# Streaming the MLP matmuls' moving operand from the last column to the first

### What is the reference?

```python
def _attn_ref(q, k, v, tau):                       # 1 x 6016 x 256 each
    qn = q / (np.linalg.norm(q, axis=1, keepdims=True) + 1e-06)
    kn = k / (np.linalg.norm(k, axis=1, keepdims=True) + 1e-06)
    s = kn.transpose(0, 2, 1) @ qn / tau           # 256 x 256
    s = s - s.max(-1, keepdims=True)
    a = np.exp(s)
    a /= a.sum(-1, keepdims=True) + 1e-09
    return v @ a

def _moe_ref(x, w_in, w_out):                      # 256 -> 2048 -> 256
    h = x @ w_in
    return (h * np.cos(h)) @ w_out

def _moe2_ref(x, w_in, w_out):                     # 256 -> 2048 -> 256
    h = x @ w_in
    return (h * (1.0 / (1.0 + np.exp(-h)))) @ w_out

# result = _moe2_ref(_moe_ref(attention))
```

### What was edited?

`backwards` turns the moving operand's view around: it starts at the last token of the block and steps by minus one element. It is put on both parts of the moving operand in `hidden`, `output1` and `output2`. The output of a `hidden` matmul thus lies in reverse order of tokens in its bank, and so do `h`, `work`, `g_hi` and `g_lo`; the second GEMM reads those from last to first, and its output has the tokens in their own order again. The stationary operands, the outputs' views, the attention matmuls, the folding of the weights and all other engines' instructions are as before.

```diff
@@ -1074,6 +1074,9 @@
             @block.tensor
             def _(pe):
 
+                def backwards(moving):
+                    return moving[:, ::-1]
+
                 def three_passes(out, w_hi, w_lo, m_hi, m_lo, start, stop):
                     nc.tensor.matmul(out, w_hi, m_hi, start=start, stop=False, skip_group_check=True)
                     nc.tensor.matmul(out, w_hi, m_lo, start=False, stop=False, skip_group_check=True)
@@ -1151,7 +1154,7 @@
                         pe.wait_ge(c22_ready, q + 1)
                     for j in range(2):
                         mm = three_passes(banks[:, to, j, 0:n], wt[:, 0, w - 1, j, :], wt[:, 1, w - 1, j, :],
-                                          xf_hi[:, t % 2, x - 1, 0:n], xf_lo[:, t % 2, x - 1, 0:n],
+                                          backwards(xf_hi[:, t % 2, x - 1, 0:n]), backwards(xf_lo[:, t % 2, x - 1, 0:n]),
                                           i in (1, 5) and j == 0, True)
                     mm.then_inc(p_done[i], 1)
 
@@ -1171,7 +1174,8 @@
                             f = 2 * j + odd
                             cols = slice(d * P, (d + 1) * P)
                             mm = three_passes(banks[:, x_bank(t, d), half, 0:n], w1out[s][:, 0, f, cols],
-                                              w1out[s][:, 1, f, cols], g_hi[:, slot, j, 0:n], g_lo[:, slot, j, 0:n],
+                                              w1out[s][:, 1, f, cols], backwards(g_hi[:, slot, j, 0:n]),
+                                              backwards(g_lo[:, slot, j, 0:n]),
                                               s == 0 and g % 4 == 0 and j == 0,
                                               s == STEPS - 1 and g % 2 == 1 and j == 1)
                         if g % 4 == 3:
@@ -1205,8 +1209,8 @@
                         at, half = OUT_AT[o]
                         for j in range(2):
                             mm = three_passes(banks[:, at, half, 0:n], o2w[s][:, 0, w - 1, j, :],
-                                              o2w[s][:, 1, w - 1, j, :], g_hi[:, place, j, 0:n],
-                                              g_lo[:, place, j, 0:n], s == 0 and o in FIRST_OF_BANK and j == 0,
+                                              o2w[s][:, 1, w - 1, j, :], backwards(g_hi[:, place, j, 0:n]),
+                                              backwards(g_lo[:, place, j, 0:n]), s == 0 and o in FIRST_OF_BANK and j == 0,
                                               s == STEPS - 1 and j == 1)
                         mm.then_inc(o_done[o], 1)
```

### What does the profiler show before the change?

How to read it: one execution, slowest core, us unless ns; L and a number is a source line. 1 busy time by engine, 2 the same in 40 slices (tenths; PEclk the granted TensorE clock), 3 DMA queues, 4 the chain that set the end, 5 groups by cost and what they waited for, 6 DMA issues and landing times. The chain is left out here.

```text
span 1082.6 us, 21169 instructions
## 1 busy us (share of the span) xinstructions
PE 1041.7 (96%) x8718; PEld 1034.2 (96%) x8718; DVE 957.0 (88%) x1061; ACT 803.8 (74%) x871; POOL 0.8 (0%) x7
## 2 busy tenths in 40 slices
PE   7976899999999999999999899999999999999998
PEld 7965899999999999999999899999999999999998
DVE  7977898999999998999887389999999999999986
ACT  7757777787887877878766478877877877876764
POOL 0000000000000000000000000000000000000000
PEclk9988899999999999999999999999999999999999
DMA  8820001213123033033135510011011011001000
GB/s 287 299 65 1 20 1 60 81 47 127 32 97 127 15 113 127 1 127 115 57 116 195 235 45 10 31 41 40 1 40 40 2 40 40 16 25 35 21 21 15
DMA packets 18285, 76.03 MB, mean 70 GB/s; under 512 B 1808, under 2 KB 5904, under 8 KB 16144
## 3 DMA queue, kind: packets, MB, share of 16 engines
q1 hardware_dynamic: 18192, 74.72, 19.5%
HBM read 47.71 MB, written 27.00 MB: 69 GB/s over the span
## 5 line engine op out<-in xcount | busy, mean ns | idle before, releaser
L1078 PE MATMUL banks<-g_hi,w1out 128*128 128x256 f32 (+1 forms) x768 | 214.8, 280 | 0.0
L1079 PE MATMUL banks<-g_lo,w1out 128*128 128x256 f32 (+1 forms) x768 | 214.6, 279 | 0.0
L1080 PE MATMUL banks<-g_hi,w1out 128*128 128x256 f32 (+1 forms) x768 | 214.5, 279 | 0.0
L1078 PE MATMUL banks<-xf_hi,h1w 128*128 128x256 f32 (+1 forms) x672 | 191.3, 285 | 22.6 <-ACT banks L455 13.8
L1078 PE MATMUL banks<-g_hi,o2w 128*128 128x256 f32 (+1 forms) x672 | 187.3, 279 | 3.7 <-DVE g_lo L869 2.2
L1078 PE MATMUL banks<-xf_hi,h2w 128*128 128x256 f32 (+1 forms) x672 | 188.0, 280 | 2.3 <-ACT s_part L463 1.6
L1079 PE MATMUL banks<-xf_lo,h1w 128*128 128x256 f32 (+1 forms) x672 | 189.6, 282 | 0.0
L1080 PE MATMUL banks<-xf_hi,h1w 128*128 128x256 f32 (+1 forms) x672 | 189.5, 282 | 0.0
L1079 PE MATMUL banks<-xf_lo,h2w 128*128 128x256 f32 (+1 forms) x672 | 187.5, 279 | 0.0
L1080 PE MATMUL banks<-xf_hi,h2w 128*128 128x256 f32 (+1 forms) x672 | 187.5, 279 | 0.0
L1080 PE MATMUL banks<-g_hi,o2w 128*128 128x256 f32 (+1 forms) x672 | 186.9, 278 | 0.0
(11 more groups left out here) (119 smaller groups left out, 2320.0 us busy)
## 6 DMA issues: line engine op xcount, KB each, us to landing
w_scr<-w_split SPq DMA_DIRECT2D x8, 1792.0 KB, 9.3
qk_raw<-qk SPq DMA_DIRECT2D x23, 512.0 KB, 4.6
h2w<-w_scr SPq DMA_DIRECT2D x4, 1792.0 KB, 8.1
o2w<-w_scr SPq DMA_DIRECT2D x4, 1792.0 KB, 8.3
form<-v_tiles SPq DMA_DIRECT2D x11, 512.0 KB, 5.1
x_scr<-xo SPq DMA_DIRECT2D x11, 512.0 KB, 3.0
form<-x_scr SPq DMA_DIRECT2D x11, 512.0 KB, 4.1
y_tiles<-xo SPq DMA_DIRECT2D x11, 512.0 KB, 5.0
```

The source lines that it names most:

```text
L1078: nc.tensor.matmul(out, w_hi, m_hi, start=start, stop=False, skip_group_check=True)
L1079: nc.tensor.matmul(out, w_hi, m_lo, start=False, stop=False, skip_group_check=True)
L1080: return nc.tensor.matmul(out, w_lo, m_hi, start=False, stop=stop, skip_group_check=True)
```

### How long did it take before?

| what | value |
| --- | --- |
| time, median of 3 runs (range) | 1085.84 us (1085.13 to 1091.54) |
| span of the profiled execution | 1082.6 us |
| TensorE matmul (PE) busy | 1041.7 us, 96%, 8718 matmuls |
| TensorE weight load (PEld) busy | 1034.2 us, 96% |
| VectorE (DVE) busy | 957.0 us, 88% |
| ScalarE (ACT) busy | 803.8 us, 74% |
| mean granted TensorE clock | 0.985 |

### What did the forecast say?

The prediction took TensorE to bound the kernel where the change acts. It added 0 for 8,352 matmuls to 1,085.84 us and forecast 1,086 us, range 1,080 to 1,098 us.

### Faster or slower?

The edit cost 0.86% of the run time.

| | before | with the change |
| --- | --- | --- |
| first measurement, median of 3 | 1085.84 us | |
| measured together, median of 11 (range) | 1090.74 us (1083.55 to 1096.08) | 1100.26 us (1097.04 to 1104.51) |
| ratio, 95% interval | | 1.0086 (1.0062 to 1.011) |
| span of the profiled execution | 1082.6 us | 1102.7 us |

The change costs 0.86%, about 9.5 us between the medians. The two profiled executions differ by more, 20 us: by their spans the one before lies near the fast end of its kernel's runs and the one after is the slowest of its kernel's. A good part of the document is about why one kernel scatters so.

The account below looks back on a forecast made before the run.

Parts of the forecast that it names:

- TensorE bounds the MLPs: From 300 to 530 us TensorE is busy 227.63 of 230 us, so any change in matmul length goes straight into the span.
- Nothing else changes: No instruction, byte or wait is removed; ScalarE and VectorE work on the same slices; the second GEMM reverses the order back.
- something other than the stream sets it: In the MLPs, a 192-column matmul takes 0.11 us, more than its columns need, so the stream does not pace it.
- A reversed run has the same rate: Streamed operand of the MLP matmuls: same count of neighbouring 4-byte elements, so the same rate; plus 0 for 8,352 matmuls.
- 256-column matmuls have one pace: In the attention part a 256-column matmul lasts 0.12 us until the next start, with about 10 ns of slack.
- The price of a column: From attention matmuls of 384 and 256 columns: 128 more cost about 0.05 us, 0.4 ns each, one per cycle at 2.4 GHz.
- The prediction's own price: Over the 8,352 matmuls, every nanosecond of start-up that a reversed operand might add would be 8 us.
- The rival of one element in two cycles: Descending operand reads halve the rate: 107 ns more per 256-column matmul, 860 us in all; slower by over 1% had 0.27.
- 1,086 us, range 1,080 to 1,098: Whole kernel: forecast time and range, with chances 0.03 faster by over 1%, 0.70 within 1%, 0.27 slower by over 1%.
- the sum of 1,085.84 us: Whole kernel: the time before, 1,085.84 us, plus 0 for the 8,352 matmuls with reversed operands.

### Why was the prediction wrong?

The main cause: read downwards, the 256-column matmuls of the MLPs cannot hold the fastest pace that they have upwards, 113.3 ns from start to start. They run at 117.8 or 120.0 ns. In the two profiled executions this is 21.2 us of matmul pace, where the spans differ by 20.1 us; the medians differ by 9.5 us. In the kernel with three tiles read upwards and three downwards in turn, every long stretch at 113.3 ns lay in upward tiles, and where upward tiles turned into downward ones the pace was lost without a wait. With only the first GEMM downwards the two stood side by side, nine gaps of 113 ns and then nine of 118 ns.

- **TensorE bounds the MLPs, and what a matmul gains or loses goes into the span.** Right. Between the two profiled executions the gaps between matmuls at the full clock grew by 21.2 us, 4.7 us came from more matmuls at the half clock, and 5.8 us of waits and other long gaps went away: 20.1 us in all, the difference of the spans.
- **Nothing else changes.** Right: VectorE and ScalarE had the same instruction counts and the same busy time within 2 us, and the attention matmuls and the 192-column ones kept their pace. At 192 columns something other than the stream sets it, as the prediction said: with half of the weight's columns, and so half of the output's partitions, in two of three passes the pace there fell from 111.7 to 97.0 ns, while at 256 columns it did not move.
- **A reversed run has the same rate, since it is one run of neighbouring 4-byte elements with the same count.** This is the step that failed, the term put at 0 for 8,352 matmuls. Neighbouring elements in descending order are not read like ascending ones at 256 columns and the full clock. Groups of 4 tokens in descending order, each read upwards, showed the same gaps of 115, 118 and 120 ns as the fully reversed stream, and groups of 32 stayed at 117.8 ns too. So the order of the addresses over the stream seems to count, more than the step between neighbours; that the groups are read in two nested loops was not ruled out as their reason. The place where the stream starts is not the reason: with all blocks moved so that a downward stream started on a multiple of 64 bytes, it ran at 120.6 ns.
- **256-column matmuls have one pace, about 0.12 us.** Also wrong, and it hid the risk. The kernel before had two paces, 113.3 and 117.8 ns, which two rows with starts to 0.01 us cannot tell apart; counts over 20 us do (179 against 172). There was a faster pace to lose. The price of a column, read as 0.4 ns from such rows, was a little higher: 174.5 ns for 384 columns and 117.3 ns for 256 make 0.45 ns. The prediction's own price, 8 us for each nanosecond on 8,352 matmuls, holds: a mean loss of 1.1 ns is the whole 9.5 us between the medians.
- **The rival of one element in two cycles, 1,950 us.** It was far too large: the loss is 0 to 6.7 ns for a matmul and not 107 ns.
- **1,086 us, range 1,080 to 1,098.** The median was 1,100.26 us. That is 14.4 us above the sum of 1,085.84 us: 4.9 us is the kernel before itself, whose median measured beside the change was 1,090.74 us, and 9.5 us the change. Most of the probability, 0.70, was put on a change within 1%, where the ratio of 1.0086 lies; that was luck as far as the mechanism goes, for the ratio is small because the kernel before ran many of its matmuls at the slower pace already, and not because the direction is free.

Why is the median difference only half of that between the two profiles? The kernel before falls into either of its paces after a hold-up and keeps it. In its profiled execution, near the fast end of its runs, about half of the 256-column matmuls were at 113.3 ns. Putting those 3,900 at 117.8 ns would cost 3,900 x 4.44 ns = 17 us, more than its whole scatter of 1083.55 to 1096.08 us. Two runs of one kernel with three tiles up and three down, on two chips, fit: 1083.61 and 1090.14 us, with about 2,900 and 2,040 matmuls at 113.3 ns, which is 860 x 4.44 ns = 3.8 us of the 6.5 us. The granted clock is a second source, with 67 and 103 gaps at the half clock in these two. Of 13 runs of the kernel before, the slowest, 1097.92 us, had a mean granted clock of 0.983 and the fastest, 1085.46 us, one of 0.989. The changed kernel, which has no fast pace to draw, goes from 1104.51 us at 0.983 to 1097.04 us at 0.989. The clock does not explain the 9.5 us, since its mean was 0.987 in these 13 runs and in the 11 of the changed kernel. How much of the scatter of the kernel before is the draw of the pace stays open, since there is only one trace of it, and so the share of the paces in the 9.5 us is argued from the two traces and not counted run by run.

The same explains why half of the change cost nothing, by the one trace of it. With the first GEMM alone read downwards the time was 1087.09 us, ratio 0.9968 (0.9941 to 0.9995): the downward matmuls paid 117.7 ns, but after each turn the upward ones went to 113.3 ns, and they could not stay in the slow pace.

Here the trace and a page of the Trainium skill part. The Trainium skill, SBUF — State Buffer, Specifications (TRN2), says that SBUF has lines of 16 bytes and that two hits in a line are enough for full bandwidth. A reversed float32 stream has four hits in each, and so have the groups of 4, yet both lost the fast pace; the measurement decides. A second place agrees in part: the Trainium skill, TensorE: Matmul & The Clock Gate, "Wait — 56ns, not 53.3ns?", has starts exactly N / 1.2 GHz apart while the array is cold and N / 2.4 GHz plus about 2.5 ns once warm; the estimate from it for 256 columns is 213.3 and 109.2 ns. At the half clock this case shows 213.3 ns, as that says. At the full clock the best steady pace here was 113.3 ns, and this case shows six others from 117.1 to 122.0 ns. Nor is what comes on top a fixed amount here: the 512-column matmuls that fold the weights start 226.7 ns apart in their steady stretch in both traces, twice 113.3 ns, which is 17 cycles of 2.4 GHz for each 16 columns.

What stays open is the mechanism inside: why the order and the place of the addresses give just these paces, and why an upward stream can stay in either of two. No run here looks below the start times of the matmuls.

### What carries over to other kernels?

Where TensorE is the bound, count its matmuls in equal stretches without waits: two counts for the same shape mean two paces, and a layout may forbid the better one. Keep streamed float32 blocks ascending and on multiples of 64 bytes; here reading downwards cost 4.4 to 6.7 ns per matmul against the fast pace, and blocks that begin 4 bytes past such a multiple about 7 ns, in one run. A cost found for all matmuls together must not be halved for half of them: reading one of two interleaved GEMMs downwards cost nothing.

### What did the runs show of the hardware that was not expected?

- A stream of identical matmuls can settle in either of two steady paces, 113.3 or 117.8 ns at 256 columns, for hundreds of matmuls, and in the trace before it changed between them for long only at hold-ups of 0.17 us and more. In the kernels that turned from fully reversed to upward tiles it reached 113.3 ns without one, and the changed kernel went from 120.0 to 117.8 ns without one.
- At the full clock the time on top of one column per cycle grew with the columns: 113.3 ns for 256 and 226.7 ns for 512, 6.7 and 13.3 ns above.
- Blocks that begin 32 bytes past a multiple of 64 ran at 118.3 ns upwards, 60 bytes past at 117.1 ns, 4 bytes past at 120.7 ns; downwards it was 117.8, 122.0 and 120.6 ns. So 32 bytes past, the downward stream was the faster one.
- At the half clock a 256-column matmul took 213.3 ns, up or down, which is one column per cycle with nothing on top. All that the direction cost, it cost at the full clock.
